# Linear attention, a mixture of experts and a dense layer in one launch: state products and outputs per head in halves of the array's columns

## The diff under test

The two heads of a pair no longer share one matmul in the state products. Each head has a stationary operand of 64 columns and writes its own 64 partitions of PSUM; the products across the two heads, which nobody used, are no longer made. The outputs have stationary and moving operand swapped: a head's state or values (64 columns) are stationary, the scaled queries or masked scores (128 tokens) are moved, and the result has features on the partitions. So the copy of the outputs is already `xT`; the logits use it, and the transposes now make the token rows for the store. The last turn falls away, and TensorE's wait for the constants moves from ahead of the first scores to the first logits. The warm-up matmuls after the attention write another bank, and the counting waits for the last copy of token rows.

```diff
             def feature_rows(n):
+                act.wait_ge(s_o, n + 1)
+                if n >= 2:
+                    act.wait_ge(s_xt, n - 1)
+                act.activation(xT[:, n % 2, :], ps[:, BO, 0:CW], ACTF.Copy).then_inc(s_xe, 1)
             def token_rows(n):
-                act.wait_ge(s_o, n + 1)
+                act.wait_ge(s_xt, n + 1)
                 if n >= 4:
                     act.wait_ge(s_xd[n % 4], 16 * (n // 4))
-                act.activation(xo[:, n % 4, :], ps[:, BO, 0:CW], ACTF.Copy).then_inc(s_xo, 1)
-            def feature_rows(n):
-                act.wait_ge(s_xt, n + 1)
-                if n >= 2:
-                    act.wait_ge(s_lg, n - 1)
-                act.activation(xT[:, n % 2, :], ps[:, BX, 0:CW], ACTF.Copy).then_inc(s_xe, 1)
+                act.activation(xo[:, n % 4, :], ps[:, BX, 0:CW], ACTF.Copy).then_inc(s_xo, 1)
...
                 if 0 <= t - 1 < NH:
-                    token_rows(t - 1)
+                    feature_rows(t - 1)
                 if 0 <= t - 2 < NH:
-                    feature_rows(t - 2)
-                if 0 <= t - 1 < NH:
-                    store_rows(t - 1)
+                    token_rows(t - 2)
+                    store_rows(t - 2)
...
             keep_warm(13)
-            pe.wait_ge(s_cst, 16)
...
                 for c in range(NCH - step_of(n)[2]):
-                    ins = pe.matmul(ps[:, BU, c * P:(c + 1) * P], kd[:, n % 2, c, :], kv_in[:, n % 4, c, 1, :],
-                                    start=True, stop=True)
+                    for hh in range(2):
+                        rows = slice(hh * DH, (hh + 1) * DH)
+                        ins = pe.matmul(ps[rows, BU, c * P + hh * DH:c * P + (hh + 1) * DH], kd[:, n % 2, c, rows],
+                                        kv_in[:, n % 4, c, 1, rows], start=True, stop=True)
                 ins.then_inc(s_a, 1)
             def outputs(n):
...
                 if n >= 1:
-                    pe.wait_ge(s_xo, n)
-                for c in range(NCH):
-                    first = half == 0 and c == 0
-                    if not first:
-                        pe.matmul(ps[:, BO, c * P:(c + 1) * P], qsT[:, m, c * P:(c + 1) * P], st[:, n % 4, c, :],
-                                  start=True, stop=False)
-                    for hh in range(2):
-                        d0 = hh * DH
-                        ins = pe.matmul(ps[:, BO, c * P + d0:c * P + d0 + DH], am[:, m, c, hh, :],
-                                        kv_in[:, n % 4, c, 1, d0:d0 + DH], start=first, stop=first or hh == 1)
-                ins.then_inc(s_o, 1)
...
                     pe.wait_ge(s_xe, n)
                 for c in range(NCH):
+                    first, cols = half == 0 and c == 0, slice(c * P, (c + 1) * P)
+                    for hh in range(2):
+                        rows = slice(hh * DH, (hh + 1) * DH)
+                        if not first:
+                            pe.matmul(ps[rows, BO, cols], st[:, n % 4, c, rows], qsT[:, m, cols],
+                                      start=True, stop=False)
+                    for hh in range(2):
+                        rows = slice(hh * DH, (hh + 1) * DH)
+                        ins = pe.matmul(ps[rows, BO, cols], kv_in[:, n % 4, c, 1, rows], am[:, m, c, hh, :],
+                                        start=first, stop=True)
+                ins.then_inc(s_o, 1)
...
+            def token_transposes(n):
+                if n >= 1:
+                    pe.wait_ge(s_xo, n)
+                for c in range(NCH):
+                    ins = pe.transpose(ps[:, BX, c * P:(c + 1) * P], xT[:, n % 2, c * P:(c + 1) * P], ident)
+                ins.then_inc(s_xt, 1)
-            for t in range(NH + 3):
+            for t in range(NH + 2):
                 if t < NH:
                     scores(t)
                     state_products(t)
                 if 0 <= t - 1 < NH:
                     outputs(t - 1)
                 if 0 <= t - 2 < NH:
-                    feature_transposes(t - 2)
-                if 0 <= t - 3 < NH:
-                    logits(t - 3)
-            keep_warm(7)
+                    logits(t - 2)
+                    token_transposes(t - 2)
+            keep_warm(7, BO)
             pe.wait_ge(s_oh, 1)
+            pe.wait_ge(s_xo, NH)
```

More of the change, by code:

```diff
@@ L399, in decayed_keys, with feature_rows @@
                 ins.then_inc(s_kd, 1)
+            def feature_rows(n):
+                act.wait_ge(s_o, n + 1)
+                if n >= 2:
+                    act.wait_ge(s_xt, n - 1)
+                act.activation(xT[:, n % 2, :], ps[:, BO, 0:CW], ACTF.Copy).then_inc(s_xe, 1)
             def token_rows(n):
-                act.wait_ge(s_o, n + 1)
+                act.wait_ge(s_xt, n + 1)
                 if n >= 4:
                     act.wait_ge(s_xd[n % 4], 16 * (n // 4))
-                act.activation(xo[:, n % 4, :], ps[:, BO, 0:CW], ACTF.Copy).then_inc(s_xo, 1)
-            def feature_rows(n):
-                act.wait_ge(s_xt, n + 1)
-                if n >= 2:
-                    act.wait_ge(s_lg, n - 1)
-                act.activation(xT[:, n % 2, :], ps[:, BX, 0:CW], ACTF.Copy).then_inc(s_xe, 1)
+                act.activation(xo[:, n % 4, :], ps[:, BX, 0:CW], ACTF.Copy).then_inc(s_xo, 1)
             def store_rows(n):
@@ L848, in outputs @@
                 if n >= 1:
-                    pe.wait_ge(s_xo, n)
-                for c in range(NCH):
-                    first = half == 0 and c == 0
-                    if not first:
-                        pe.matmul(ps[:, BO, c * P:(c + 1) * P], qsT[:, m, c * P:(c + 1) * P], st[:, n % 4, c, :],
-                                  start=True, stop=False)
-                    for hh in range(2):
-                        d0 = hh * DH
-                        ins = pe.matmul(ps[:, BO, c * P + d0:c * P + d0 + DH], am[:, m, c, hh, :],
-                                        kv_in[:, n % 4, c, 1, d0:d0 + DH], start=first, stop=first or hh == 1)
-                ins.then_inc(s_o, 1)
-            def feature_transposes(n):
-                pe.wait_ge(s_xo, n + 1)
-                if n >= 1:
                     pe.wait_ge(s_xe, n)
                 for c in range(NCH):
-                    ins = pe.transpose(ps[:, BX, c * P:(c + 1) * P], xo[:, n % 4, c * P:(c + 1) * P], ident)
-                ins.then_inc(s_xt, 1)
+                    first, cols = half == 0 and c == 0, slice(c * P, (c + 1) * P)
[9 more added lines that the diff above has]
+                ins.then_inc(s_o, 1)
             def logits(n):
@@ L874, in logits @@
                     pe.wait_ge(s_sml, 16)
+                    pe.wait_ge(s_cst, 16)
                 for c in range(NCH):
```

## The computation

```python
# q, k, v: (2, 8, 768, 64) float32; per head, in blocks of 64 tokens:
intra = (q_b @ k_b.T * Dmask) @ v_b            # Dmask = lam**(i-j), lower triangle
inter = (q_b * lam_pow) @ kv_state
out[block] = intra + inter
kv_state = lam**block * kv_state + (k_b * rev_pow).T @ v_b
# x = out as (1536 tokens, 512 features)
e = argmax(x @ w_gate + modality_bias[modality_id])    # 8 experts, w_gate 512 x 8
y[token] = gate * relu(x @ w1[e]) @ w2[e]              # 512 -> 1024 -> 512
h = y @ w_in; out = (h * clip(h + 3, 0, 6) / 6) @ w_out  # 512 -> 2048 -> 512
```

## Baseline

| what | us |
|---|---|
| device time, median of 3 executions | 533.38 (531.12 to 534.24) |
| device time of the profiled execution | 533.99 |
| its span in the profile | 532.0 |
| TensorE busy in it | 508.0 (95%) |
| VectorE busy | 247.9 (47%) |
| ScalarE busy | 203.5 (38%) |
| GpSimd busy | 46.8 (9%) |
| stretch from the first state product to the end of the last logits | 13.58 to 91.19 |
| granted TensorE clock in that stretch | 0.50 until about 29, then 1.00 |

### One profiled run, no edit

How to read it: one execution, slowest core, us unless ns; L and a number is a source line. 1 busy time by engine, 2 the same in 40 slices (tenths; PEclk the granted TensorE clock), 3 DMA queues, 4 the chain that set the end, 5 groups by cost and what they waited for, 6 DMA issues and landing times.

```text
span 532.0 us, 7603 instructions
## 1 busy us (share of the span) xinstructions
PE 508.0 (95%) x2774; PEld 443.1 (83%) x2775; DVE 247.9 (47%) x430; ACT 203.5 (38%) x318; POOL 46.8 (9%) x51
## 2 busy tenths in 40 slices
PE   4999999578999999999999999999999999999995
PEld 1899998358999999999988888888888888888884
DVE  3535554746655363444455434454344544445322
ACT  1233332037544252343354333543334434344331
POOL 5022220360000000000000000030000020000002
PEclk8589999689999999999999999999999999999998
DMA  5877751199332424333322422244222244220002
GB/s 165 190 237 227 230 171 46 25 307 369 110 140 80 158 82 155 105 131 116 121 80 90 139 88 80 79 160 156 83 79 80 102 127 168 80 79 0 1 1 79
DMA packets 48622, 65.35 MB, mean 123 GB/s; under 512 B 4944, under 2 KB 32592, under 8 KB 48592
## 3 DMA queue, kind: packets, MB, share of 16 engines
q1 hardware_dynamic: 39984, 55.09, 32.1%
q0 software_dynamic: 1920, 6.29, 3.3%
q10 hardware_dynamic: 6688, 3.56, 2.2%
HBM read 58.12 MB, written 6.29 MB: 121 GB/s over the span
## 4 chain that ended last, share of the span: by engine, by line
PE 91%; DMA 4%; DVE 2%; POOL 1%; issue 1%; ACT 0%; SPq 0%; DVEq 0%; POOLq 0%; ACTq 0%
PE ps L972 13%; PE ps L970 13%; PE ps L971 13%; PE ps L938 12%; PE ps L940 12%; PE ps L939 12%; PE ps L857 4%; PE ps L830 3%; PE ps L839 3%; PE ps L853 2%; PE ps L876 2%; DMA w_raw<-in_moe_w 1%; PE ps L866 1%; DMA mask<-powers 1%; DMA srt<-x_scratch,ids 1%
## 5 line engine op out<-in xcount | busy, mean ns | idle before, releaser
L714 DVE TENSOR_TENSOR w_lo<-w_raw,w_hi 128x1024 fp32r<-128x1024 f32 x80 | 94.7, 1222 | 67.7 <-ACT w_hi L455 67.6
L938 PE MATMUL ps<-x_hi,w_hi 128*128 128x512 f32 (+2 forms) x320 | 120.0, 375 | 0.8 <-DVE h_lo L750 0.6
L940 PE MATMUL ps<-x_hi,w_lo 128*128 128x512 f32 (+2 forms) x320 | 119.5, 373 | 0.0
L939 PE MATMUL ps<-x_lo,w_hi 128*128 128x512 f32 (+2 forms) x320 | 119.3, 373 | 0.0
L455 ACT ACTIVATE w_hi<-w_raw 128x1024 fp32r<-128x1024 f32 x80 | 80.6, 1052 | 57.0 <-PE ps L972 50.9
L785 DVE SCALAR_TENSOR_TENSOR gated<-relu,ps 128x512 f32<-128x512 f32 x48 | 33.0, 687 | 101.2 <-ACT relu L519 100.3
L519 ACT ACTIVATE relu<-ps,half 128x512 f32<-128x512 f32 x48 | 33.0, 688 | 117.7 <-PE ps L940 117.7
L970 PE MATMUL ps<-w_hi,h_hi 128*128 128x512 f32 x192 | 75.6, 394 | 0.0
L972 PE MATMUL ps<-w_hi,h_lo 128*128 128x512 f32 x192 | 75.4, 393 | 0.0
L971 PE MATMUL ps<-w_lo,h_hi 128*128 128x512 f32 x192 | 74.9, 390 | 0.0
L938 PEld LDWEIGHTS ps<-x_hi,w_hi 128*128 128x128 f32 x320 | 60.1, 188 | 9.8 <-issue 1.1
(11 more groups left out here) (127 smaller groups left out, 527.4 us busy)
## 6 DMA issues: line engine op xcount, KB each, us to landing
w_raw<-in_moe_w SPq DMA_DIRECT2D x32, 512.0 KB, 4.5
w_raw<-in_moe_w_in SPq DMA_DIRECT2D x24, 512.0 KB, 3.3
w_raw<-in_moe_w_out SPq DMA_DIRECT2D x24, 512.0 KB, 4.9
qk_in<-in_qk SPq DMA_DIRECT2D x16, 384.0 KB, 4.5
kv_in<-in_kv SPq DMA_DIRECT2D x16, 384.0 KB, 3.5
x_scratch<-xo ACTq DMA_DIRECT2D x16, 192.0 KB, 4.4
mask<-powers SPq DMA_DIRECT2D x8, 64.0 KB, 5.0
cst<-in_cst ACTq DMA_DIRECT2D x1, 404.0 KB, 6.3
```

Of the source, the lines that this page charges most:

```text
L714: dve.tensor_tensor(w_lo[:, p % 2, part, :], w_raw[:, p % 4, part, :], w_hi[:, p % 2, part, :].bitcast(F32), ALU.subtract).then_inc(s_wlo, 1)
L938: pe.matmul(bank_out, sh_, mh_, start=(z == 0), stop=False)
L939: pe.matmul(bank_out, sh_, ml_, start=False, stop=False)
L940: ins = pe.matmul(bank_out, sl_, mh_, start=False, stop=(z == len(pairs) - 1))
```

## On the chip

The kernel now needs 2.8% less time.

The changed kernel took 517.18 us (median, 515.78 to 521.09) beside 532.33 us (531.12 to 534.24) for the kernel before: ratio 0.9724, interval 0.9658 to 0.9789, 15 us faster. Measured again beside seven other executions of the kernel before, it took 517.26 us beside 531.29, ratio 0.9753 (0.9673 to 0.9833). The profiled execution took 516.2 us. The executions of the kernel before differ: 25 more of them have a median of 529.75 us (526.85 to 534.37), so the gain is 12.6 to 15 us, by which of them it is set beside. Medians and ratios leave out slow executions, of which there were two, near 580 us at a granted clock of 0.87, both of the kernel with the state products alone split.

What follows compares the result with a forecast made beforehand. TensorE was taken to set the attention's pace. From 533.4 us, about 11 come off for 16 steps, 1.5 return for input waits and 1.2 come off the tail: about 522.7, put as 523, range 518 to 532.

Steps and rivals of the forecast that it cites:

- The main cause: Attention outputs: two heads in halves of the array's columns run side by side, 0.44 us per chunk instead of 0.67.
- The terms of a turn: Each attention step: outputs 0.7 us less, state products 0.2 less, array shape change 0.1 to 0.2 more; net 0.7 us.
- the change of array shape: Each attention turn: one more change of array shape may cost 0.1 to 0.2 us.
- halves of the rows work side by side: Scores in TensorE: twelve records in two row halves take 0.87 us, six full-height state records 0.86, so the halves overlap.
- The end of the attention: Tail becomes outputs, one copy, logits; of 3.05 us from copy to first VectorE step, 1.2 us come off.
- The step that failed: Early half-clock steps: a saved record is worth more, but the first state product waits for the same mask; no extra priced.
- The waits for inputs: Attention steps: DMA queues need 3.2 us per step, the turn shrinks to about 3.7; occasional waits give back 1.5 us.
- What follows the attention: Rest of the program after the attention: moves up unchanged.

## Review

### Why the prediction had the mechanism right and the sum too small

The forecast was 523 us, from 518 to 532, faster. Measured were 517.18 us against 532.33, faster by 15.2 us where 10 to 11 were forecast. The direction held; the time lies 0.8 us below the range. Part of the 15.2 lies in the kernel before: the forecast started from 533.38 us, and other executions of it have medians of 531.29 and 529.75, which makes the gain 14.0 and 12.6 us.

**The main cause.** The kernel is faster because the outputs of two heads, each in its own half of the array's columns, run side by side. It was forecast that two heads in two halves of the array's columns would run side by side, and they did. An output record of 64 columns starts every 0.055 us when the heads alternate, and a chunk takes 0.44 us instead of 0.67. With nothing changed but the order, one head after the other, a record took 0.11 us, the turn rose from 3.64 to 4.43 us and the kernel from about 517 to 528.22 us. A turn of the kernel before takes 4.35 us. The overlap is the gain: without it the turn would be no shorter. The 0.11 us of a record had been read from records whose stationary operand is 128 columns wide; that one of 64 columns costs the same was a guess that came true.

**The terms of a turn.** 0.7 us per turn was forecast and 0.71 measured, by terms that were each a little off: 0.63 for the outputs (forecast 0.7), 0.31 for the state products (0.2), 0.24 lost, 0.20 of them for the change of array shape (forecast 0.1 to 0.2) and the rest on the transposes. That shape change is no detail: with the state products alone split, it took 0.20 of their 0.31 us back, and the kernel took 530.19 us beside 529.75. The prediction also set six state records, 0.86 us, beside twelve scores records, 0.87, and took from it that halves of the rows work side by side. The 0.86 is not all records, as the block of two chunks in the kernel before shows:

```profile
43.52 0.64 PE ps L839 x4
```

Two records more take 0.22 us, 0.11 each, so by this estimate six are 0.66 us and 0.20 come on top, the size of the other changes of shape. Twelve scores records in 0.87 us are still fewer than 0.11 each, so the conclusion stands.

**The end of the attention.** 1.2 us was forecast for the copy and the transposes that no longer stand ahead of the last logits. From the last copy to VectorE's first step it is 1.78 us instead of 3.05, so 1.27.

**The step that failed.** The prediction said that in the half-clock steps a saved record is worth more but that the first state product still waits for the same mask, and priced the extra at nothing. The first state product did start at 13.58 us in both. But by the start of step 5's scores the changed kernel was 6.50 us ahead, against 3.5 by the forecast's 0.7 per turn (nearer 3, as the first turn has no outputs), with 1.5 still to come off for waits. In the profiled kernel before, the half clock lasted until 29.4 us, and the state products of step 4 started at 34.55 us, although their keys had been ready since 30.49. With the idle gap ahead of the first state product bridged by dummy matmuls, so that its clock stayed full, they started at 29.41, when their keys and values had landed, and step 5's scores at 33.20 us instead of 38.28. With the gap bridged in both kernels, the changed one was ahead by only 1.08 us at that point. So about 5 of the 6.5 us are half-clock time of the kernel before, spent while the load was already there, and not work that the change took away. How many there are differs between executions: 528.15 us is the median of the kernel before at a mean clock of 0.975 and above, 532.94 at 0.968 and below. The changed kernel started the same step at 28.64 us, behind the same load, with a clock that rose at 21 us, and within 0.4 us of that in its other traces, where it rose at 18.3 or 21 us or was full throughout. None of its traces stays at half clock from the gap to 29.4 us, so what it would lose then is not shown, nor whether the change itself brings the rise forward. At one clock the last logits are 10.7 us apart, the sum that was forecast for the attention. That is partly luck: the first five turns gave 1.08 us where 0.7 each less the 1.5 make 2.0, and the end 2.5 where 1.9 was forecast. The 16.15 us between the two profiled executions (91.19 and 75.04) are that and the clock.

**The waits for inputs.** 1.5 us was taken off. In the changed kernel's trace one turn, that of step 4, is 0.44 us longer than its like, and none later, at a DMA share of 0.84 to 0.86 from 40 to 60 us. At full clock in both kernels the load of step 4 costs more of the gain: 1.08 us are left of 3 to 3.5 for the first turns, so about 2 us by this estimate. It is one load, and not the share of the queues that the prediction went by. In the profiled changed kernel it was issued only at 22.76 us, behind masks and small tables, and took 5.0 us to land.

**What follows the attention** was forecast unchanged, and this term was wrong too: it is 1.55 us shorter in the traces. In the kernel before, the chain from the last logits on reads:

```profile
91.19 2.75 PE ps L816 x7
93.94 0.08 PE ps L894
```

and the timeline of the kernel after:

```profile
75.64 1.46 PE L815 MATMUL ps<-zeros 128*128 128x512 bf16 x6
...
77.07 0.22 PE L896 MATMUL ps<-oh,tri_b 128*128 128x96 bf16 x1
```

Seven warm-up matmuls stand ahead of the counting. In the kernel before they ran mostly at half clock (0.50 from 92 to 94 us), took 2.75 us and held the counting up until 93.73, where its operand had been ready at 93.18. In the kernel after they ran at full clock, and the counting waited for VectorE instead. The stretch from VectorE's first step on the logits to its `in_lane` masks is 0.66 us shorter. Another 0.64 is the first expert weights' load, 6.79 us instead of 7.43, and the last 0.25 lie in small steps between the two. These two were read from one trace each and not tested; with such loads between 5.5 and 7.4 us over the runs, the second may be chance.

### What to carry to other kernels

Where a product has a stationary operand of 64 columns, two of them with outputs in different halves of the partitions run side by side where they alternate in the instruction stream: one half after the other, the turn took 4.43 us instead of 3.64, and the split was worth nothing. Keep neighbouring blocks in one array shape, since each change of shape from half to full columns costs 0.2 us here, which ate most of the gain of splitting the smaller block alone. And when a stretch at half clock lies on the chain, look for the load that bounds it before pricing it: a full clock gives back only the time behind that load, here about 5 us of the 8 that half of the stretch would be.

### What the runs showed of the hardware

- The queue of two heads overlaps a little even when they don't alternate. With all of one head ahead of the other, the last chunk of the first ran beside the first chunk of the second, four records each.
- The clock's fall is not fixed to the idle gap's start. With TensorE idle from about 8 to 13.58 us, it had fallen by 10 us in the kernel before, by 11 in the kernel after and only between 12 and 12.5 us in the kernel with the state products alone split. It rose again at 29.4, 21 and 29.4 us. With 24 bridging matmuls, which left TensorE idle from 11.72 to 13.58 us, it fell at about 14.2, after TensorE had started again.
- Idle time of 1.6 us in all between 26 and 29 us, most of it in waits for inputs, was followed in one execution of the changed kernel by another 3 us at half clock. In the kernels bridged throughout, 1.4 us up to 29.4 and 1.6 us up to 29 were followed by none.
